# Reordered attention steps, a narrower last values tile, and earlier loads, splits and first gather in a fused attention and expert kernel

**Trace summary.** The page is one execution under the profiler, slowest core; times in us unless marked ns, Lnnn a source line. Parts: engine busy times, 40 slices in busy tenths (PEclk is TensorE's granted clock), DMA queues, the critical chain, the costliest instruction groups (busy, mean ns, idle before and its releaser), DMA issues. The chain is left out here.

```text
span 1152.8 us, 19294 instructions
## 1 busy us (share of the span) xinstructions
PE 1085.3 (94%) x6170; PEld 911.9 (79%) x6170; DVE 613.1 (53%) x1355; ACT 441.4 (38%) x917; POOL 451.0 (39%) x496
## 2 busy tenths in 40 slices
PE   3899999999889999999999999999599999999996
PEld 3788878888778888888888888888378888888885
DVE  4899998888443344444444444444662329580510
ACT  4677777786331112211111111211333344344342
POOL 4588888887300000000000000000146768885761
PEclk9999999999999999999999999999799999999999
DMA  8788889986120000000000000001672436562100
GB/s 179 211 233 248 238 232 276 239 237 169 59 92 19 20 19 19 18 18 18 18 18 18 18 18 18 18 9 40 215 249 72 150 119 192 190 226 66 56 26 1
DMA packets 66058, 123.54 MB, mean 107 GB/s; under 512 B 9326, under 2 KB 20606, under 8 KB 65986
## 3 DMA queue, kind: packets, MB, share of 16 engines
q1 hardware_dynamic: 61650, 110.55, 32.8%
q0 software_dynamic: 4032, 11.50, 3.2%
q10 hardware_dynamic: 304, 0.57, 0.2%
HBM read 70.52 MB, written 16.14 MB: 75 GB/s over the span
## 5 line engine op out<-in xcount | busy, mean ns | idle before, releaser
L890 POOL TENSOR_SCALAR mean<-ssum 128x1 f32<-128x1 f32 x17 | 3.2, 190 | 440.7 <-ACT sq L1018 440.7
L1100 DVE TENSOR_TENSOR gs<-scores,sig 128x512 f32<-128x512 f32 x54 | 37.3, 691 | 207.1 <-ACT sig L1024 207.1
L1024 ACT ACTIVATE sig<-scores 128x512 f32<-128x512 f32 x54 | 32.3, 598 | 249.1 <-PE scores L68 249.1
L439 PE MATMUL heads_out<-v_hl,pTH 128*128 128x208 f32 x480 | 121.3, 287 | 0.0
L1602 DVE CAST wH<-w_raw 128x1024 fp32r<-128x1024 f32 x56 | 49.5, 885 | 128.3 <-PE ph L1452 84.7
L441 PE MATMUL heads_out<-v_hl,pTL 128*128 128x208 f32 x480 | 115.5, 275 | 0.0
L418 PE MATMUL turned<-ident,probs 128*128 128x128 f32 (+1 forms) x480 | 75.8, 266 | 22.4 <-DVE pTL L634 18.9
L441 PEld LDWEIGHTS heads_out<-v_hl,pTL 128*128 128x128 f32 x480 | 92.3, 192 | 0.0
L439 PEld LDWEIGHTS heads_out<-v_hl,pTH 128*128 128x128 f32 x480 | 92.1, 192 | 0.0
L951 PE MATMUL py<-woH,sH 128*128 128x512 f32 x216 | 87.3, 404 | 4.9 <-DVE sL L1111 4.9
L65 PE MATMUL scores<-gvH,xH 128*128 128x512 f32 x216 | 89.2, 413 | 2.3 <-DMA wr<-w_router 2.3
(11 more groups left out here) (219 smaller groups left out, 2884.2 us busy)
## 6 DMA issues: line engine op xcount, KB each, us to landing
w_raw<-w SPq DMA_DIRECT2D x64, 512.0 KB, 4.3
kH_st<-kH SPq DMA_DIRECT2D x64, 144.0 KB, 2.7
kL_st<-kL SPq DMA_DIRECT2D x62, 144.0 KB, 2.9
gv_raw<-gv_chunks SPq DMA_DIRECT2D x12, 512.0 KB, 5.4
v_raw<-v_pairs SPq DMA_DIRECT2D x16, 320.0 KB, 3.4
q_raw<-q_pairs SPq DMA_DIRECT2D x16, 288.0 KB, 3.4
k_raw<-k_pairs SPq DMA_DIRECT2D x16, 288.0 KB, 4.4
q_st<-qH SPq DMA_DIRECT2D x32, 144.0 KB, 2.9
```

Source lines behind the costliest of these rows:

```text
L439: pe.matmul(out[:, 0:WIDE], pTH[g % 2][:, part], values, start=False, stop=False, skip_group_check=True)
```

**Starting point.**

| what | value |
|---|---|
| median of 3 runs | 1156.04 us (1154.57 to 1156.32) |
| profiled execution, its own time | 1154.56 us |
| its span | 1152.8 us |
| TensorE (PE) busy | 1085.3 us, 94% |
| VectorE (DVE) busy | 613.1 us, 53% |
| ScalarE (ACT) busy | 441.4 us, 38% |
| GpSimd (POOL) busy | 451.0 us, 39% |
| 60 to 300 us (attention): PE, DVE, ACT, POOL busy | 224.05, 213.50, 175.91, 189.60 us of 240 |

**Computes.**

```python
B, H, S, D = 4, 8, 576, 64
# attention, per head
scores = q @ k.T / sqrt(D); causal mask; a = softmax(scores)
local = a @ v
q_p = phi(q)                            # where(x > 0, x, exp(x) - 1) + 1
mem_out = (q_p @ M_prev) / (q_p @ z_prev + 1e-6)
attn = g * mem_out + (1 - g) * local    # g = sigmoid(beta), per head
# gated layer: 2304 tokens, d_model 512, d_ff 1536
xn = x / rms(x) * rms_g
x = (silu(xn @ w_gate) * (xn @ w_val)) @ w_out
# experts: 8, F = 1024
e = argmax(x @ w_gate2)
out = max_prob[e] * sigmoid(x @ w_output_gate[:, e]) * (relu(x @ w1[e]) @ w2[e])
```

**Change tried.** Six things are changed. In each attention step the values product is issued ahead of the transposes. The values tile of 64 rows is computed 64 rows x 130 columns instead of 128 x 208. The loads of the second pair of k and q are issued from ScalarE's queue instead of from within the list of the first stacks. The first half of the second gated product of tile 0 is moved into the attention block. The splits of the first two pieces of w_out move ahead. The gather of the first tile of the experts is issued at the end of the gated block into a tile of its own, and its transposes come ahead of the matmuls that pick the token lists.

```diff
 def value_product(g):
-    pe.matmul(out[:, MEM_AT + SHIFT[a]:MEM_AT + SHIFT[a] + 2 * DV], phi_st[n % 2][a][:, P * i:P * i + P],
+    pe.matmul(out[0:rows, MEM_AT + SHIFT[a]:MEM_AT + SHIFT[a] + 2 * DV],
+              phi_st[n % 2][a][:, P * i:P * i + rows],
               mz_hl[n % 2][:, a, :, :].rearrange("p t c -> p (t c)"),
               start=True, stop=True, skip_group_check=True)
     pe.wait_ge(low_done, g + 1)
+    first, wide = (0, WIDE) if i < FULL else (SHIFT[a], 2 * DV)
+    to = out[0:rows, first:first + wide]
     for j in range(i + 1):
-        part = slice(j * rows, j * rows + P)
-        values = v_hl[n % 2][:, j, :, :, :].rearrange("p a t c -> p (a t c)")[:, FROM[a]:FROM[a] + WIDE]
-        pe.matmul(out[:, 0:WIDE], pTH[g % 2][:, part], values, ...)
-        last = pe.matmul(out[:, 0:WIDE], pTL[g % 2][:, part], values, ...)
+        part = slice(j * rows, (j + 1) * rows)
+        values = v_hl[n % 2][:, j, :, :, :].rearrange("p a t c -> p (a t c)")
+        values = values[:, FROM[a] + first:FROM[a] + first + wide]
+        pe.matmul(to, pTH[g % 2][:, part], values, ...)
+        last = pe.matmul(to, pTL[g % 2][:, part], values, ...)
...
 for g in range(STEPS + 4):
     if g < STEPS:
         score_tile(g)
+    if 0 <= g - 4 < STEPS:
+        value_product(g - 4)
     if 0 <= g - 2 < STEPS:
         turn_probs(g - 2)
     if g == STEPS + 1:
         turn_tile()
-    if 0 <= g - 4 < STEPS:
-        value_product(g - 4)
 gated_products(pe, sh, 0, 0).then_inc(sh["gv_done"], 1)
+gated_products(pe, sh, 1, 1, range(H * D // P // 2))
...
 # SyncE, first stacks
 sp.wait_ge(qk_split, 1)
-load_k(1)
 stack_rows(1, q_st, qH, qL)
-load_q(1)
...
 # ScalarE, attention
 stack_low_k()
+act.dma_start(k_raw[:, :], k_pairs[1]).then_inc(k_loaded, 16)
 phi_exponent(0)
 high_phi(0)
+act.dma_start(q_raw[:, :], q_pairs[1]).then_inc(q_loaded, 16)
...
 # ScalarE, gated layer
+if is_tile(t, 0):
+    out_high(1)
 sigmoid(t, 1, par)
-if is_tile(t, 0):
-    out_high(0)
-    out_high(1)
...
+out_high(0)
 sigmoid(0, 0, 0)
 both(act, body)
...
 # VectorE, gated layer
 hidden(t, 1, par)
-if is_tile(t, 0):
-    out_low(0)
-    out_low(1)
...
+out_low(0)
 hidden(0, 0, 0)
+out_low(1)
 both(dve, body)
...
 # GpSimd, end of the gated layer (before: first in the experts' block, into xg[0])
+pool.wait_ge(sh["ids_known"], 1)
+for par in range(2):
+    pool.wait_ge(y_stored[par], 16 * HALF)
+pool.wait_ge(filled, 16)
+pool.indirect_dma_start(sh["x_first"][:, :], None, y_dram[:, :],
+                        bass.IndirectOffsetOnAxis(sh["ids_first"][:, 0:1], 0)
+                        ).then_inc(sh["gathered"][0], 16)
...
 # TensorE, experts
 pe.transpose(py[0:BLOCKS - P, P:2 * P], sh["lists"][:, P:BLOCKS], ident[:, :]).then_inc(lists_turned, 1)
+turn_x(0)
 pe.wait_ge(lists_ready, 2)
...
-turn_x(0)
```

More of the change, by code:

```diff
@@ L52, in out_piece, with gated_products @@
     return w_out[2 * c * P:2 * (c + 1) * P, :].rearrange("(k p) n -> p k n", p=P)
-def gated_products(pe, sh, b, c):
+def gated_products(pe, sh, b, c, part=None):
     KD, FC = H * D // P, 512
@@ L61, in gated_products @@
     cols = slice(c * FC, (c + 1) * FC)
-    for k in range(KD):
+    for k in part or range(KD):
         first, end = k == 0, k == KD - 1
@@ L435, in value_product @@
                 pe.wait_ge(low_done, g + 1)
+                first, wide = (0, WIDE) if i < FULL else (SHIFT[a], 2 * DV)
+                to = out[0:rows, first:first + wide]
                 for j in range(i + 1):
-                    part = slice(j * rows, j * rows + P)
-                    values = v_hl[n % 2][:, j, :, :, :].rearrange("p a t c -> p (a t c)")[:, FROM[a]:FROM[a] + WIDE]
[L439 to L442, removed]
+                    part = slice(j * rows, (j + 1) * rows)
+                    values = v_hl[n % 2][:, j, :, :, :].rearrange("p a t c -> p (a t c)")
+                    values = values[:, FROM[a] + first:FROM[a] + first + wide]
+                    pe.matmul(to, pTH[g % 2][:, part], values, start=False, stop=False, skip_group_check=True)
+                    last = pe.matmul(to, pTL[g % 2][:, part], values, start=False, stop=(j == i), skip_group_check=True)
                 last.then_inc(pv_done, 1)
@@ L931, in products @@
                 when_apart(pe, hid_ready, m - 1, pe_passed)
-                gated_products(pe, sh, (par + c) % 2, c).then_inc(gv_done, 1)
+                rest = range(KD // 2, KD) if is_tile(t, 0) and c == 1 else None
+                gated_products(pe, sh, (par + c) % 2, c, rest).then_inc(gv_done, 1)
             def turn_of(t, par, what, src, ready, count):
@@ L1288, in experts_program, with x_of @@
         xg = [sb(f"xg{i}", [P, ROW]) for i in range(2)]
+        def x_of(j):
+            return xg[j % 2] if j else sh["x_first"]
         xT = sb("xT", [P, KD, P])
@@ L1316, in experts_program @@
         ids_ready = sem("ids_ready")
-        gathered = [sem(f"gathered{i}") for i in range(2)]
+        gathered = sh["gathered"]
         scattered = [sem(f"scattered{i}") for i in range(2)]
@@ L1349, in _ @@
         def _(pool):
-            pool.indirect_dma_start(xg[0][:, :], None, y_dram[:, :],
-                                    bass.IndirectOffsetOnAxis(sh["ids_first"][:, 0:1], 0)
-                                    ).then_inc(gathered[0], 16)
             pool.wait_ge(ids_ready, 1)
@@ L1409, in _ @@
         def _(pe):
[L1410 to L1417, removed]
             def turn_x(j):
@@ L1425, in turn_x @@
                 for k in range(KD):
-                    mm = pe.transpose(ptx[:, k * P:(k + 1) * P], xg[j % 2][:, k * P:(k + 1) * P], ident[:, :])
+                    mm = pe.transpose(ptx[:, k * P:(k + 1) * P], x_of(j)[:, k * P:(k + 1) * P], ident[:, :])
                 mm.then_inc(x_turned, 1)
+            pe.transpose(py[:, 0:P], sh["lists"][:, 0:P], ident[:, :])
+            pe.transpose(py[0:BLOCKS - P, P:2 * P], sh["lists"][:, P:BLOCKS], ident[:, :]).then_inc(lists_turned, 1)
+            turn_x(0)
+            pe.wait_ge(lists_ready, 2)
+            pe.wait_ge(taken_ready, 2)
+            pe.matmul(py[:, 256:256 + SLOTS], listsT[:, 0, :], taken[:, 0, :], start=True, stop=False)
+            pe.matmul(py[:, 256:256 + SLOTS], listsT[0:BLOCKS - P, 1, :], taken[0:BLOCKS - P, 1, :], start=False,
+                      stop=True).then_inc(ids_picked, 1)
+            pe.wait_ge(tables, 2)
             def turn_h(j, c):
@@ L1499, in router @@
                 act.wait_ge(gathered[j % 2], 16 * (j // 2 + 1))
-                act.activation(ex[:, j, :], xg[j % 2][:, DM:DM + NE], ACT.Exp, accum_out=esum[:, j:j + 1]
+                act.activation(ex[:, j, :], x_of(j)[:, DM:DM + NE], ACT.Exp, accum_out=esum[:, j:j + 1]
                                ).then_inc(exp_done, 1)
-                act.activation(eo[:, j:j + 1], xg[j % 2][:, DM + NE:DM + NE + 1], ACT.Exp, scale=-1.0
+                act.activation(eo[:, j:j + 1], x_of(j)[:, DM + NE:DM + NE + 1], ACT.Exp, scale=-1.0
                                ).then_inc(exp_done, 1)
@@ L1593, in _ @@
             dve.tensor_copy(listsT[0:BLOCKS - P, 1, :], py[0:BLOCKS - P, P:2 * P]).then_inc(lists_ready, 1)
-            dve.wait_ge(ids_picked, 1)
-            dve.tensor_copy(ids_all[:, :], py[:, 256:256 + SLOTS]).then_inc(ids_ready, 1)
             def high_part(e, i):
@@ L1604, in low_part @@
             def low_part(e, i):
+                if e == 1 and i == 0:
+                    dve.wait_ge(x_turned, 1)
+                    dve.wait_ge(exp_done, 2)
                 if e == 0:
@@ L1625, in _ @@
             low_x(0)
+            dve.wait_ge(ids_picked, 1)
+            dve.tensor_copy(ids_all[:, :], py[:, 256:256 + SLOTS]).then_inc(ids_ready, 1)
             for i in range(3, PIECES):
@@ L1681, in layer_program @@
         sh["lists"] = nc.alloc_sbuf_tensor_at("lists", [P, BLOCKS], F32, offset=LISTS_AT)
+        sh["gathered"] = [ctx.enter_context(nc.semaphore(f"gathered{i}")) for i in range(2)]
         for name in ("cc", "ids_known", "w_high_act", "w_ready"):
@@ L1691, in layer_program @@
         sh["wL"] = nc.alloc_sbuf_tensor_at("wL", [P, 2, pieces, 1024], F32R, offset=at_wL)
+        sh["x_first"] = nc.alloc_sbuf_tensor_at("x_first", [P, ROW], F32, offset=at_wL + 4 * pieces * 1024)
         sh["g_loaded"] = ctx.enter_context(nc.semaphore("g_loaded"))
```

**Forecast.** TensorE, busy 94% of the span, was taken to set the pace almost everywhere. Attention -4, start -1.5, gated entry -2 and experts' first tile -1 summed to -8.5 us: 1148 us, range 1138 to 1158.

**Outcome.** Run time went down by 0.5%.

The changed kernel takes 1149.72 us (median of 11 runs, 1144.35 to 1152.09), the kernel before 1155.21 us (median of 11 runs, 1153.05 to 1157.9). The ratio is 0.995, with a 95% interval of 0.994 to 0.996: faster by about 5.5 us.

The account below looks back on a forecast made before the run.

Parts of the forecast that it names:

- The narrow tile: Attention, 64-row values tile: ten matmuls a head shrink from 208 to 130 columns, 0.45 us a head, 14 us gained.
- reaches the next score tile in full: Attention: TensorE doesn't wait in the stretch with the cut value matmuls, so the whole 0.45 us a head is saved.
- The new order: Attention: values product ahead of transposes waits for the reduction emptying heads_out; TensorE resumes 0.3 us later a head, 10 us lost.
- The start: Kernel start: the 3.6 us wait for probs loses about 1.5 us, as first stacks no longer queue behind pair 1's loads.
- The entry of the gated layer: First gated tile: the 3.3 us wait for sL loses about 2 us, as the first two w_out splits move ahead.
- The experts' first tile: Experts' start: about 1 us of ScalarE's 4.7 us wait goes, as gather and transposes no longer follow the list work.

**Why the prediction was right in its sum and wrong in its steps.**

The forecast was 1148 us, 8 us less than the 1156.04 us measured first; the kernel came out 5.5 us faster (1149.72 against 1155.21 us, ratio 0.995). The main cause of the gain is twofold, and each part was measured by itself. With the narrow values tile as the only change the kernel took 1149.77 us, 5.2 us less by the ratio of 0.9955, and attention 281.4 instead of 288.8 us. With only the moved splits and products at the entry of the gated layer it took 1148.63 us, 6.7 us less by the ratio of 0.9942, and that layer 516.5 instead of 520.2 us. Together that is 11 to 12 us; with the early gather undone the changed kernel does reach 1144.06 us, a ratio of 0.9915, about 10 us. The early gather gives 4 to 5 us of it back (by the ratios 4.0 us; the two stages around it take 9.7 and 297.1 us without it, 11.3 and 301.3 us with it). Stage times are from one execution each, and attention differed by up to 2.2 us between four executions with the same code in it.

Step by step:

- **The narrow tile, forecast 14 us, measured 7.4 in attention and 5.2 in the time.** The cut of the ten value matmuls of the 64-row tile was right, even too small: 0.53 us a head instead of 0.45. The step that failed is that the saving "reaches the next score tile in full" and so the end. TensorE did get to the last score tile of the head earlier, but there it only took away VectorE's idle time: VectorE's wait for that tile fell from 11.1 to 3.0 us in 220 us, and a head still takes 8.53 us instead of 8.76. VectorE was busy for 89% of attention before; that was on the table, and I counted TensorE as the only bound. That VectorE is all of the other bound isn't shown: its wait for ScalarE's high part pTH grew from 9.1 to 11.9 us in the same window, and no run made either engine faster.
- **The new order, forecast 10 us lost, measured 1.0 to 3.2 in attention and nothing certain in the time.** With the transposes put back in front, attention took 281.5 us, with the values product in front 282.5 to 284.7 us in four runs. The kernel took 1148.31 us (ratio 0.994, 0.9918 to 0.9962) with the old order, so the times don't tell the two apart. What was right is the mechanism: TensorE's wait changed from pTL (18.9 us) to the reduction to o_sb (20.0 us). What was wrong is the step from a later restart to a longer head: I added 0.3 us a head to waits that were there, but between 60 and 280 us TensorE waited 14.6 us for o_sb with the new order, 0.57 us a head, and 16.7 us for pTL with the old one, 0.65 us a head. The wait is exchanged, not lengthened; a head took 8.54 to 8.63 us with the new order and 8.53 with the old.
- **The two errors cancelled.** Forecast -14 + 10 = -4 us for attention, and the changed kernel's trace shows -4.1 us (three more traces with the same attention code -5.5 to -6.3). That the total came so near was luck: each term was off by some 7 us or more, and a right total was no evidence for either.
- **The start, forecast 1.5 us.** Nothing of the mechanism came. The wait for probs was 3.7 us against 3.6, because ScalarE still waits 3.8 us for the last stack kL_st ahead of its second exponent, and SyncE had issued that stack only 0.4 us earlier (by 13.18 us instead of 13.56). The first score tile started 0.7 us earlier in this execution, but between 14.5 and 15.2 us in four other kernels with the same start, so that this is no gain either (before: 14.3 us).
- **The entry of the gated layer, forecast 2 us, measured 3.7 in the layer and 6.7 (5.1 to 8.4) in the time.** The mechanism held: the wait of 3.3 us for sL went in full, as two pieces of w_out are split before instead of in the middle of VectorE's first tile. The changed kernel itself gained 5.4 us; most of the 1.7 us more is the granted clock, 0.73 between 310 and 315 us before and 1.00 after: seven matmuls of the kernel before stand there with 0.63 us instead of 0.39, and from 312.3 to 315.7 us eight of them start 0.43 us apart instead of 0.23, which is 1.6 us. Whether the moved work has a part in this isn't shown: with that alone the clock was 0.66 for 5 us in the profiled execution, but that was the second slowest of ten, and five of the others had a higher mean clock than any execution of the kernel before. The forecast had no term for the clock.
- **The experts' first tile, forecast 1 us gained, measured 5.4 us lost by the stages and 4.0 by the times.** Two things were missed. First, the gather was moved ahead of the place where all engines wait for one another, and they waited for its landing too: 4.5 us from ids_first to the next block instead of 0.85. With only the gather put behind that place, the wait was 0.9 us again and the kernel took 1145.22 us. Second, the picked lists now reach GpSimd just as VectorE begins five passes in a row, and the second gather took 6.23 us to issue instead of 1.69, so that TensorE waited 2.9 us for it, after which its clock fell to 0.50 for 2 us. With VectorE held still for it the gather took 0.95 us, and the wait and that fall were gone.

On the second point the Trainium skill, SBUF — State Buffer, section "Who interferes with whom", says that a VectorE operation with two inputs in SBUF contends with a GpSimd instruction that reads SBUF, and that a DMA seen to stall under VectorE is one whose descriptors GpSimd makes. The trace agrees that a gather is held up by passes of that kind (w_raw and wH in, 1.2 us each). But the same section tells of a probe in which TENSOR_TENSOR did not stall a DMA, and infers that making descriptors needs the write side alone; here such a row went with 6.23 us against 0.95 us, and the measurement decides. In all seven executions in which VectorE ran, the gather's issue ended 0.83 to 0.84 us behind the end of such a pass: of the fifth in the changed kernel and with the old order, of the first in the other five. With the gather put behind the block's end it was issued 0.36 us into the same row of five and still got in behind the first pass, so it took 1.69 us.

What stays open: why the gather had to wait for all five passes in the changed kernel (6.23 us, and 6.24 us with the attention order put back) and for one in that last case; and why the clock didn't fall at the gated entry in three of the four profiled executions with the values product in front, and did in all four with the transposes in front and in one with the new order. If that is the order's doing, the new order wins back there what it costs in attention; four executions of each don't show it. In all of them TensorE stood still for 2.2 to 2.3 us before it.

**What to carry to other kernels.**

When one engine is 93% busy and the next 89%, don't count a cut on the first in full: read the second engine's waits for the first before (here 12.2 us for score tiles in 220). They fell by 6.5 us, and the heads in that window got shorter by 5.8 us, 0.23 of 8.76 us each, though 17 us of work went from all heads. This is one case; it doesn't show that such waits are always the limit. Don't issue a transfer ahead of a point where all engines meet unless its landing is due there anyway; put it first behind that point, and let the arithmetic that doesn't need it run in its shadow. A GpSimd gather here wanted a gap in VectorE's row of two-input passes, not only its indices: its issue took 0.95 us with VectorE idle and up to 6.24 us with it running.

**What the runs showed of the hardware that I had not expected.**

- A matmul with 64 stationary columns and 130 moving ones starts every 0.06 us, one with 128 and 208 every 0.11 us. The mean durations, 225 and 289 ns, are several times these distances, but their difference, 0.06 us, is close to that of the distances, 0.05. The changed kernel, timeline:

```profile
297.72 0.22 PE L442 MATMUL heads_out<-v_hl,pTL 128*64 128x130 f32 x1
297.78 0.22 PE L441 MATMUL heads_out<-v_hl,pTH 128*64 128x130 f32 x1
```

- The end of a block waits for a gather that GpSimd has issued in it, though no instruction of that block waits for it: 4.5 us instead of 0.9.
- An indirect gather's issue took 0.95 us with VectorE held still, and 1.69 or 6.23 us under VectorE's passes; under them it ended 0.83 us behind the end of a pass each time.
- TensorE's clock fell to its lower level once more, for 2 us, after the waits of 2.9 and 3.9 us for this gather, and not in the runs without that wait.
- A small GpSimd operation on one column (`esum`) took 1.03 us under VectorE's row, in the run with the gather behind the block's end, and 0.21 us without it, in that with VectorE at rest.
